# Linear attention, a rank-32 mixing MLP and a gated MLP: PSUM banks given out by reader, a backward decay scan, another order at the loop's seam, and one Block for both parts

## The chip, the cores and the metric

The kernel runs on one core of one Trainium2 chip. The metric is the device time of one execution in microseconds. The kernel before takes 839.85 us, the median of three runs (838.29 to 839.89). The profiled execution took 840.14 us, of which the trace covers a span of 838.4 us.

The engines are named as in the profile: PE is TensorE's matmuls, PEld its weight loads, DVE is VectorE, ACT is ScalarE, POOL is GpSimd, and SP is SyncE, which here issues most of the DMAs. A q behind an engine's name stands for its sequencer (branches, semaphores, DMA issues).

## The reference

Three blocks follow on each other, for 4 batches, sequence 768, model width 384 (8 heads of 48).

```python
f = 1.0 / (1.0 + np.exp(-f_logit))                       # decay, per element of k
for t in range(S):                                       # [B,H,D,D] state
    state = f[:, :, t, :, None] * state + np.einsum('bhd,bhe->bhde', k[:, :, t], v[:, :, t])
    y[:, :, t] = np.einsum('bhd,bhde->bhe', q[:, :, t], state)
...
h = x.transpose(0, 2, 1) @ U @ V                         # over the sequence, rank 32
u = x + h.transpose(0, 2, 1)
x2 = u + np.maximum(u @ w_ch1, 0.0) @ w_ch2              # 384 -> 1536 -> 384
...
h = gelu_tanh(x2 @ w_in)                                 # 384 -> 1024
u, v = h[..., :512], h[..., 512:]
v_s = einsum('ts,bsd->btd', w_sg, layernorm(v) * g_ln) + b_sg
out = x2 + (u * v_s) @ w_out                             # 512 -> 384
```

## The kernel before, in words

**Attention.** The recurrence is worked in chunks of 128 rows, six to a batch. A *unit* is one chunk of one pair of heads (112 rows of the transposed layout: two heads at 48 rows in windows of 64); there are four pairs, so 24 units s = 0 to 23 in a batch. For each unit TensorE transposes f, q and k into the tile ps_t (`transpose_unit`, L664); VectorE's `decays` makes the running product of f (the scan of L494), kd = k x scan (L497), the reciprocal of the scan (L499) and qd = q x that reciprocal (L501); ScalarE's `heads_apart` (L354) writes the two heads of kd apart. TensorE's `scores_unit` then makes two 128x128 score blocks (L689) and transposes kd (L691); VectorE's `mask` (L506) multiplies the scores by a causal mask on their way to SBUF, while ScalarE copies the transposed kd to SBUF (L399, kd_rows). `y_unit` adds the state's part (L703) and the masked scores' part (L707) into y and makes the update of the state (L710). After the fourth unit of a chunk, VectorE's `end_chunk` updates the smallest decay (`decay_min`, L514) and the state (L526, L531), and ScalarE evacuates y (x_raw, L409). The next chunk's work on TensorE passes `chunk_read`, which waits for both. Outside the alone stage it stands in `scores_unit`, as scores and y lie in the two banks of one tile ps_s.

**Order of stages.** Each engine's program is written out by hand; nothing is planned by a scheduler, and waits are on semaphores.
1. `attention_alone(0)`: batch 0's attention. In one turn TensorE runs scores of a unit, y of the unit before, a few filler matmuls (`keep_busy`, L647) and the transposes of the unit after. Meanwhile ScalarE and POOL split the weights into high and low parts (L36, L322) and POOL computes gates of f (L300).
2. A loop of three turns, `body(b + 1, b)`: the attention of the next batch beside the first MLP of this one. The MLP is cut into items: one "mix" (x @ U, twelve matmuls on L618, then L624/L626 with V), six "uT", and bundles of nine matmuls (L42 to L44: three products of high and low parts). A slot s of the body runs transposes, an item, scores of unit s-1, another item, y of unit s-1; slot 0 holds the mix and slot 24 closes the last unit. VectorE has the same slots.
3. `body(None, 3)`: the last batch's MLP alone.
4. `gated_mlp`, in a Block of its own, then two further parts that run only where the flag (made from `decay_min`) is set: a general attention and both MLP parts again. They stand in Blocks of their own, and every engine asks the flag with an If in each of the three (L1406). The data here never set it.

Each Block ends with a barrier over all engines (L870 and the like).

## Time and profile before

| what | value |
|---|---|
| median of three runs | 839.85 us (838.29 to 839.89) |
| profiled execution | 840.14 us |
| its span in the trace | 838.4 us |
| PE busy | 789.8 us (94%), 4951 matmul records |
| DVE busy | 466.4 us (56%) |
| ACT busy | 279.2 us (33%) |
| POOL busy | 149.1 us (18%) |
| alone attention | 0 to 84.2 us |
| three loop bodies | 84.2 to 475.5 us |
| last MLP body | 475.5 to 560.3 us |
| gated MLP | 560.3 to 824.2 us |
| after the last matmul's result | 824.2 to 838.4 us |

A busy share of 94% is a mean over stages that differ, so the stages are read one by one. A row of a timeline gives the start in the span, the time of one or a few like instructions, the engine, the line and the tiles (out<-in); behind it in brackets stands how long the engine was idle before and what released it. The row of PEclk on the page is the clock granted to TensorE in tenths of 2.4 GHz; half of it, 0.50 in the windows, is 1.2 GHz.

### The profile page before, as it was taken

Reading aid. Unit: us, or ns where it says so; the run is one execution under the profiler, and the core shown is the slowest. Engines: PE = TensorE matmul, PEld = TensorE weight load, DVE = VectorE, ACT = ScalarE, POOL = GpSimd, SP = SyncE. Lnnn points to the kernel's source line nnn. Section 1 sums busy time; section 2 is a strip of 40 time slices with the busy share of each in tenths; the row PEclk is TensorE's granted clock in tenths of the full one; section 3 lists DMA queues with packets and bytes.
Section 4 is the critical chain, followed back from the end, with each engine's and each line's share of the span. In section 5 each row is a group of like instructions: output and inputs, shape, how many; then the busy total and the mean of one; then the engine's idle time right before and its main releaser. Section 6 shows DMA issues by size and latency. Waiting matters only on the chain. (4 is left out here: it accounts for less than half of the span.)

```text
span 838.4 us, 13367 instructions
## 1 busy us (share of the span) xinstructions
PE 789.8 (94%) x4951; PEld 762.2 (91%) x4951; DVE 466.4 (56%) x960; ACT 279.2 (33%) x654; POOL 149.1 (18%) x132
## 2 busy tenths in 40 slices
PE   8878999999899999899999999989999999999992
PEld 7777999999799999899999999989998998998992
DVE  6986676775566776477677341227625535435330
ACT  3554442332342242343243230306324214214210
POOL 2554110000100000100000001214503503503200
PEclk9986999999999999999999999999999999999997
DMA  9857222322322222222200012024012002000001
GB/s 137 163 145 108 39 39 39 67 38 39 68 39 39 49 56 39 69 37 40 39 29 1 30 57 76 29 89 142 25 38 76 1 31 83 1 29 29 1 20 44
DMA packets 116031, 44.40 MB, mean 53 GB/s; under 512 B 102128, under 2 KB 113392, under 8 KB 115952
## 3 DMA queue, kind: packets, MB, share of 16 engines
q1 hardware_dynamic: 112752, 38.65, 23.6%
q10 hardware_dynamic: 3200, 4.72, 1.6%
q8 instruction: 48, 0.79, 0.4%
q14 instruction: 31, 0.25, 0.1%
HBM read 33.92 MB, written 9.44 MB: 52 GB/s over the span
## 5 line engine op out<-in xcount | busy, mean ns | idle before, releaser
L42 PE MATMUL ps_m<-uT_h,w_h 128*128 128x384 f32 x288 | 103.4, 359 | 0.0
L42 PE MATMUL ps_m<-hid_h,w_h 128*128 128x384 f32 x288 | 102.1, 354 | 0.0
L43 PE MATMUL ps_m<-uT_l,w_h 128*128 128x384 f32 x288 | 97.0, 337 | 0.0
L44 PE MATMUL ps_m<-uT_h,w_l 128*128 128x384 f32 x288 | 96.9, 337 | 0.0
L43 PE MATMUL ps_m<-hid_l,w_h 128*128 128x384 f32 x288 | 96.5, 335 | 0.0
L44 PE MATMUL ps_m<-hid_h,w_l 128*128 128x384 f32 x288 | 96.5, 335 | 0.0
L36 ACT ACTIVATE hid_h<-ps_m 128x384 fp32r<-128x384 f32 x96 | 47.2, 492 | 143.4 <-PE ps_m L44 143.4
L474 DVE SCALAR_TENSOR_TENSOR hid_l<-ps_m,hid_h 128x384 fp32r<-128x384 f32 x96 | 53.5, 557 | 69.7 <-ACT hid_h L36 69.0
L499 DVE RECIPROCAL decay<-scan 112x128 f32<-112x128 f32 x96 | 90.5, 943 | 0.0
L354 ACT ACTIVATE kd_apart<-kd 48x128 f32<-48x128 f32 x192 | 59.0, 307 | 41.3 <-DVE kd L497 37.7
L42 PE MATMUL psum<-w_sgT_h,vn_h 128*128 128x384 f32 x192 | 64.2, 334 | 0.0
L43 PE MATMUL psum<-w_sgT_l,vn_h 128*128 128x384 f32 x192 | 64.1, 334 | 0.0
L44 PE MATMUL psum<-w_sgT_h,vn_l 128*128 128x384 f32 x192 | 64.1, 334 | 0.0
L707 PE MATMUL ps_s<-raw,scores 128*128 128x48 f32 x384 | 57.2, 273 | 4.0 <-DVE scores L506 4.0
L707 PEld LDWEIGHTS ps_s<-raw,scores 128*128 128x128 f32 x384 | 54.1, 201 | 4.9 <-DVE scores L506 4.9
L304 POOL TENSOR_TENSOR x_l<-x_raw,x_h 128x384 fp32r<-128x384 f32 x24 | 24.4, 1018 | 190.9 <-ACT x_h L36 190.8
L399 ACT ACTIVATE kd_rows<-ps_u 128x112 f32<-128x112 f32 x72 | 19.1, 265 | 113.8 <-PE ps_u L691 112.2
L1160 DVE SCALAR_TENSOR_TENSOR spatial<-psum,gain,bias 128x384 f32<-128x384 f32 x32 | 19.7, 616 | 64.2 <-PE psum L44 64.2
L43 PEld LDWEIGHTS ps_m<-uT_l,w_h 128*128 128x128 f32 x288 | 54.8, 190 | 0.0
L42 PEld LDWEIGHTS ps_m<-uT_h,w_h 128*128 128x128 f32 x288 | 54.5, 189 | 0.1
L44 PEld LDWEIGHTS ps_m<-uT_h,w_l 128*128 128x128 f32 x288 | 54.4, 189 | 0.0
L43 PEld LDWEIGHTS ps_m<-hid_l,w_h 128*128 128x128 f32 x288 | 54.4, 189 | 0.0
(153 smaller groups left out, 1767.4 us busy)
## 6 DMA issues: line engine op xcount, KB each, us to landing
raw<-f_logit_dram SPq DMA_DIRECT2D x24, 192.0 KB, 3.2
raw<-q_dram SPq DMA_DIRECT2D x24, 192.0 KB, 4.0
raw<-k_dram SPq DMA_DIRECT2D x24, 192.0 KB, 4.6
raw<-v_dram SPq DMA_DIRECT2D x24, 192.0 KB, 4.8
raw_weights<-moe_w_ch_dram SPq DMA_DIRECT2D x8, 576.0 KB, 4.2
x_dram<-stage ACTq DMA_DIRECT2D x8, 576.0 KB, 3.1
out_dram<-o_sb SPq DMA_DIRECT2D x24, 192.0 KB, 1.9
x_a<-x_dram SPq DMA_DIRECT2D x2, 1152.0 KB, 6.4
```

The costliest lines, as they stand in the source:

```text
L36: return nc.scalar.activation(out, src, func)
L42: nc.tensor.matmul(out, lh, rh, start=start, stop=False)
L43: nc.tensor.matmul(out, lh, rl, start=False, stop=False)
L44: return nc.tensor.matmul(out, ll, rh, start=False, stop=stop)
L304: nc.gpsimd.tensor_tensor(xs[1][:, c, :], x_raw[:, c, :], xs[0][:, c, :].bitcast(F32), ALU.subtract)\
L354: nc.scalar.activation(kd_apart[rows, s % 2, r, :], kd[rows, s % 3, :], ACT.Copy)\
L399: nc.scalar.activation(kd_rows[:, (s - 1) % 2, :], kd_rows_bank(alone), ACT.Copy)\
L474: nc.vector.scalar_tensor_tensor(out=hid[1][:, i, :], in0=src, scalar=0.0, in1=hid[0][:, i, :].bitcast(F32), op0=ALU.max, op1=ALU.subtract ...
L499: nc.vector.reciprocal(dec, scan[:, :]).then_inc(decay_done, 1)
L707: mm = nc.tensor.matmul(ps_y[:, col:col + D], scores[:, s % 2, r, :], head_cols(c % RING, 2 * hp + r), start=c == 0, stop=c == 0 or r == 1)
L1160: nc.vector.scalar_tensor_tensor(out=spatial[:, i % 2, :], in0=src[:, 0:NT], scalar=gain[:, tile:tile + 1], in1=bias[:, cols], op0=ALU.mul ...
```

## The change

Four things are changed; the matmuls that compute are the same in number and size, and so are the loads and stores.

**Banks by reader.** Scores and the transposed kd of a unit go to one bank, 128 + 128 + 112 columns side by side, and one multiplication with a three-part mask (ones over the kd part) moves all 368 columns to SBUF. ScalarE's copy of kd is gone. y has a bank of its own (ps_y), and `chunk_read` stands in `y_unit` in every stage. In the alone stage, scores alternate between two banks.

**Backward scan.** The reciprocal of the whole scan is gone. Instead, the reciprocal of the scan's last column is taken, and a second scan runs backward over f: after[t] is the product of f from t+1 on. Then qd = after x last_decay x q, one operation with two multiplications.

```diff
-                nc.vector.reciprocal(dec, scan[:, :]).then_inc(decay_done, 1)
+                nc.vector.reciprocal(last, scan[:, P - 1:P]).then_inc(decay_done, 1)
+                nc.vector.tensor_tensor_scan(backwards(after[:, 0:P - 1]), backwards(ps_t[0:ROWS, 1:P]),
+                                             cap[:, 0:P - 1], 1.0, ALU.mult, ALU.min).then_inc(after_done, 1)
+                dve.wait_ge(after_done, n + 1)
                 dve.wait_ge(decay_done, n + 1)
-                nc.vector.tensor_tensor(qd[:, s % 3, :], ps_t[0:ROWS, P:2 * P], dec, ALU.mult)\
+                nc.vector.scalar_tensor_tensor(out=qd[:, s % 3, :], in0=after[:, :], scalar=last,
+                                               in1=ps_t[0:ROWS, P:2 * P], op0=ALU.mult, op1=ALU.mult)\
                     .then_inc(qk_done, 1)
...
+        def backwards(x):
+            (step, n) = x.ap[-1]
+            return bass.AP(x.tensor, x.offset + step * (n - 1), [x.ap[0], [-step, n]])
...
-                nc.vector.tensor_tensor(scores[:, s % 2, :, :], scores_banks(alone), mask2, ALU.mult)\
-                    .then_inc(mask_done, 1)
+                nc.vector.tensor_tensor(masked[:, s % 2, :], scores_bank(s, alone)[:, 0:2 * P + ROWS], mask3[:, :],
+                                        ALU.mult).then_inc(mask_done, 1)
...
-                if alone and s:
+                if alone and s >= 2:
+                    pe.wait_ge(mask_done, n - 1)
+                elif not alone:
                     pe.wait_ge(mask_done, n)
-                    pe.wait_ge(kd_rows_done, n)
-                if not alone:
-                    chunk_read(a, s)
...
-                if alone:
-                    chunk_read(a, s, True)
+                chunk_read(a, s, alone)
                 pe.wait_ge(mask_done, n + 1)
-                pe.wait_ge(kd_rows_done, n + 1)
...
-                nc.vector.tensor_tensor(decay_min[:, :], decay_min[:, :], decay[:, c % 2, :, P - 1], ALU.min)\
+                nc.vector.tensor_tensor(decay_min[:, :], decay_min[:, :], last_decay[:, c % 2, :], ALU.min)\
```

VectorE's order in a slot of the loop, before and after; the plain rows from `hid_l` are the MLP's.

```order
L494 SCALAR_TENSOR_TENSOR scan<-ps_t,cap 112x128 [waits qk_done,kd_done,transposed]
L497 TENSOR_TENSOR kd<-ps_t,scan 112x128 [waits scan_done]
L499 RECIPROCAL decay<-scan 112x128
L501 TENSOR_TENSOR qd<-ps_t,decay 112x128 [waits decay_done]
L472 REGISTER_ALU
L474 SCALAR_TENSOR_TENSOR hid_l<-ps_m,hid_h 128x384 [waits hi_done]
L506 TENSOR_TENSOR scores<-ps_s,causal 128x256 [waits scores_done]
```

In the changed kernel the same place reads as follows.

```order
L498 SCALAR_TENSOR_TENSOR scan<-ps_t,cap 112x128 [waits qk_done,kd_done,transposed]
L501 TENSOR_TENSOR kd<-ps_t,scan 112x128 [waits scan_done]
L503 RECIPROCAL last_decay<-scan 112x1
L504 SCALAR_TENSOR_TENSOR after<-ps_t,cap 112x127
L510 SCALAR_TENSOR_TENSOR qd<-after,last_decay,ps_t 112x128 [waits decay_done,after_done]
L476 REGISTER_ALU
L478 SCALAR_TENSOR_TENSOR hid_l<-ps_m,hid_h 128x384 [waits hi_done]
L516 TENSOR_TENSOR masked<-ps_s,mask 128x368 [waits scores_done]
```

One operation of 128 columns became one of a single column and one of 127, and the mask grew by 112 columns; nothing changed places.

**The seam of the loop bodies.** On TensorE the transposes of unit 0 come first in a body, ahead of the mix; those of unit 1 follow the nine transposes of x; y of unit 0 moves from slot 1 to slot 2; in slot 24 scores come before the first item and y between the two. VectorE and ScalarE follow that order. The second store of x2 of a body moves from ScalarE's queue to SyncE's, between the loads of the next turn.

```diff
-                    if s > 1 and a is not None and s < UNITS:
+                    if a is not None and s != 1 and s < UNITS:
                         transpose_unit(a, s)
+                    if a is not None and s == 2:
+                        y_unit(a, 0)
+                    if a is not None and s == UNITS:
+                        scores_unit(a, s - 1)
                     for item in before:
                         mlp(b, item)
-                    if s <= 1 and a is not None:
-                        transpose_unit(a, s)
                     if s == 0 and b is not None:
                         for ahead in share(1)[0:CT]:
                             transposed_x(ahead)
-                    if a is not None and s >= 1:
+                    if a is not None and s == 0:
+                        transpose_unit(a, 1)
+                    if a is not None and 1 <= s < UNITS:
                         scores_unit(a, s - 1)
+                    if a is not None and s == UNITS:
+                        y_unit(a, s - 1)
                     for item in after:
                         mlp(b, item)
-                    if a is not None and s >= 1:
+                    if a is not None and 2 <= s < UNITS:
                         y_unit(a, s - 1)
...
+        def store_x2(queue, b, th):
+            queue.wait_ge(x2_done, (b * TH + th + 1) * CT)
+            dst = x2_dram[bass.ds(b, 1), :, :, th * NT:(th + 1) * NT]
+            queue.dma_start(dst.rearrange("b c p t -> p (b c) t"), stage[:, :, :]).then_inc(stage_free, 16)
...
-                    with sp.Fori(1, B) as a:
                         for c in range(NC):
+                    load_chunk(1, c)
+                with sp.Fori(2, B) as a:
+                    for c in range(RING):
                             load_chunk(a, c)
+                    store_x2(sp, a - 2, 1)
+                    for c in range(RING, NC):
+                        load_chunk(a, c)
+                store_x2(sp, B - 2, 1)
```

TensorE at the start of a body before: the last two mix products with U, the transposes of unit 0, and the transposes of x.

```order
L618 MATMUL ps_m<-x_h,U 128x384 [waits x_lo]
L618 MATMUL ps_m<-x_l,U 128x384
L654 ISA
L656 ISA [waits gate_done]
L662 REGISTER_ALU [waits raw_in0]
L664 MATMUL ps_t<-ident,raw 112x128 [waits qk_done]
L664 MATMUL ps_t<-ident,raw 112x128 x2
L600 MATMUL ps_m<-ident,x_raw 128x128 x9
```

The changed body begins with these rows.

```order
L769 UNCONDITIONAL_BRANCH [waits stage_free]
L769 ISA
L666 ISA [waits gate_done]
L672 REGISTER_ALU [waits raw_in0]
L674 MATMUL ps_t<-ident,raw 112x128 [waits qk_done]
L674 MATMUL ps_t<-ident,raw 112x128 x2
L622 ISA
L626 ISA [waits x2_added]
L628 MATMUL ps_m<-x_h,U 128x384 [waits x_lo]
```

The wait for the gate (gate_done) and the load (raw_in0) of the next batch now stands at the head of the body, ahead of the mix.

**One Block.** Both parts and the two flagged ones are written as functions for each engine and called one after the other in a single Block. One If on each engine, behind the gated part, holds all three flagged parts, with barriers (`meet`) inside it. The gated part takes PSUM banks 0 to 3 first, and TensorE waits for the whole of x2 (`first_part_done`) at its first use of bank 4; ScalarE and POOL wait for it at the gated part's start, SyncE ahead of the w_out loads.

```diff
+        def if_flagged(engine):
+            engine.wait_ge(common["flag_ready"], 1)
+            return engine.If(engine.value_load(common["flag"][0:1, 0:1]) > 0)
+        with nc.Block() as block:
+            @block.sync
+            def _(sp):
+                attention_part["sync"](sp)
+                gated_part["sync"](sp)
+                with if_flagged(sp):
+                    meet(sp, 1)
+                    general_part["sync"](sp)
+                    meet(sp, 2)
+                    attention_again["sync"](sp)
+                    gated_again["sync"](sp)
...
-            start = (GROUPS - len(kinds)) % BANKS if first else par * GROUPS
+            start = (2 * GROUPS - len(kinds)) % BANKS if first else (1 - par) * GROUPS
...
+                    if first and bank == FIRST_BANKS_OF_X2:
+                        pe.wait_ge(first_part_done, ALL_X2)
```

TensorE's rows at the boundary of the two parts before, with the branch out of the one Block and into the other:

```order
L44 MATMUL ps_m<-hid_h,w_l 128x384
L56 UNCONDITIONAL_BRANCH
L1181 UNCONDITIONAL_BRANCH [waits barrier_Pool_Activation_PE_DVE_SP_release]
L42 MATMUL psum<-w_in_h,x_a_h 128x512 [waits w2_x2_lo,w2_w_lo]
L43 MATMUL psum<-w_in_l,x_a_h 128x512
```

And in the changed kernel:

```order
L42 MATMUL ps_m<-hid_h,w_h 128x384
L43 MATMUL ps_m<-hid_l,w_h 128x384
L44 MATMUL ps_m<-hid_h,w_l 128x384
L42 MATMUL psum<-w_in_h,x_a_h 128x512 [waits w2_x2_lo,w2_w_lo]
L43 MATMUL psum<-w_in_l,x_a_h 128x512
```

The two branches and the wait for the barrier between them are gone; the wait for x2_done stands twelve groups of three matmuls later.

## Rows read from the trace of the kernel before

**Rows 1.** The page: the granted clock of TensorE in 40 slices.

```profile
PEclk9986999999999999999999999999999999999997
```

**Rows 2.** Windows: us, busy of PE, PEld, DVE, ACT, POOL (x), PEclk, DMA, GB/s.

```profile
0.00:84.20 84.20, 69.30 (x475) 64.31 (x476) 64.46 (x149) 40.73 (x100) 34.46 (x31) 0.85 0.82 138
84.20:475.50 391.30, 375.03 (x2526) 364.15 (x2525) 257.11 (x559) 132.12 (x363) 33.15 (x36) 0.99 0.25 41
...
561.30:564.70 3.40, 3.40 (x9) 2.63 (x8) 0.37 (x1) 0.72 (x2) 0.00 (x0) 0.50 1.01 305
...
49.29:56.12 6.83, 6.03 (x30) 6.02 (x29) 4.44 (x11) 3.56 (x10) 3.41 (x2) 0.50 0.69 178
```

**Rows 3.** Waits of PE from 0 to 84 us: us in total, times, longest.

```profile
PE ps_m L689 <- DVE scores L506: 6.4, 12, 0.8
PE ps_s L703 <- issue: 5.8, 4, 1.8
```

**Rows 4.** Groups of VectorE from 0 to 84.2 us: busy us, mean ns | idle before.

```profile
L499 DVE RECIPROCAL decay<-scan 112x128 f32<-112x128 f32 x24 | 22.6, 942 | 0.0
L506 DVE TENSOR_TENSOR scores<-ps_m,causal 128x256 f32<-128x256 f32 x24 | 9.9, 413 | 1.8 <-PE ps_m L691 1.8
...
L501 DVE TENSOR_TENSOR qd<-ps_m,decay 112x128 f32<-112x128 f32 x12 | 3.5, 291 | 0.4
```

**Rows 5.** Timeline of VectorE, 42.5 to 51 us.

```profile
42.60 0.41 DVE L494 TENSOR_TENSOR_SCAN scan<-ps_m,cap 112x128 f32<-112x128 f32 x1
...
44.77 1.28 DVE L514 TENSOR_TENSOR decay_min<-decay_min,decay 112x4 f32<-112x4 f32 x1
```

**Rows 6.** Timeline of PE, 42.5 to 60 us.

```profile
47.67 0.43 PE L703 MATMUL ps_s<-state,qd 112*128 112x96 f32 x2 [1.79 <-issue]
...
50.13 1.20 PE L689 MATMUL ps_m<-qd,kd_apart 112*128 112x128 f32 x4 [0.80 <-DVE scores L506]
...
57.02 0.61 PE L689 MATMUL ps_m<-qd,kd_apart 112*128 112x128 f32 x4
...
58.66 0.49 PE L664 MATMUL ps_t<-ident,raw 128*112 128x128 f32 x3
```

**Rows 7.** Waits of PE from 84 to 560 us.

```profile
PE ps_s L689 <- DVE state L531: 6.7, 12, 0.6
PE ps_s L707 <- DVE scores L506: 4.0, 3, 1.7
...
PE ps_t L664 <- DVE qd L501: 1.9, 3, 0.6
```

**Rows 8.** Waits of PEld from 84 to 560 us.

```profile
PEld ps_s L689 <- DVE state L531: 10.5, 12, 0.9
PEld ps_s L703 <- DVE scores L506: 5.0, 15, 0.7
```

**Rows 9.** Timeline of all engines in a slot of the first body, 136.9 to 139 us.

```profile
137.29 0.42 DVE L506 TENSOR_TENSOR scores<-ps_s,causal 128x256 f32<-128x256 f32 x1 [0.17 <-PE ps_u L691]
...
138.87 0.35 PE L707 MATMUL ps_s<-raw,scores 128*128 128x48 f32 x2
```

**Rows 10.** Timeline at the first seam, 83 to 90 us: POOL's gates.

```profile
86.25 1.62 POOL L300 TENSOR_TENSOR raw<-raw,one 128x384 f32<-128x384 f32 x2
```

**Rows 11.** Line 583 on VectorE's sequencer, 344 to 350 us: the loop's jump back.

```profile
L583 DVEq COMPARE_BRANCH  x1: 63/63/63, 345.8 to 345.8; - x1
L583 DVEq FUSED_REGOPS  x1: 63/63/63, 349.0 to 349.0; - x1
```

**Rows 12.** Timeline of PE at the boundary of the parts, 555 to 562 us.

```profile
560.33 0.47 PE L42 MATMUL psum<-w_in_h,x_a_h 128*128 128x512 f32 x1 [2.23 <-PEq L56]
```

**Rows 13.** Line 870, barriers: ns min/median/max, first and last start in us.

```profile
L870 SPq EVENT_SEMAPHORE  x2: 17/17/17, 826.5 to 838.4; - x2
```

**Rows 14.** Line 1406, the Ifs: ns min/median/max, first and last start in us.

```profile
L1406 SPq COMPARE_BRANCH  x3: 45/50/50, 827.1 to 833.4; - x3
...
L1406 PEldq COMPARE_BRANCH  x3: 342/4403/4486, 827.2 to 833.6; - x3
```

More of the change, by code:

```diff
@@ L2 @@
 from concourse import mybir
-from contextlib import ExitStack, nullcontext
+from contextlib import ExitStack
 F32 = mybir.dt.float32
@@ L82, in attention_and_first_mlp @@
         scan = sb("scan", [ROWS, P])
-        decay = sb("decay", [ROWS, 2, HP, P])
+        after = sb("after", [ROWS, P])
+        last_decay = sb("last_decay", [ROWS, 2, HP])
         qd = sb("qd", [ROWS, 3, P])
@@ L328, in body, with scalar @@
                     lo_of_x(a, NC - 1)
[L329 to L341 removed]
+            if given_x is None:
+                constants()
+                body(0, True)
+                with pool.Fori(1, B) as a:
+                    body(a, False)
+            else:
+                body(None, True)
+            later["lo_of_weights"](pool)
+            later["lo_of_x2"](pool)
+        def scalar(act):
             def exp(a, c):
@@ L389, in body @@
                     if b is not None and s == FIRST_HALF_DONE + 2:
-                        store_x2(b, 0)
+                        store_x2(act, b, 0)
                     before, after = halves(s) if b is not None else ([], [])
+                    if a is not None and not alone and s == 0:
+                        heads_apart(a, s)
                     for item in before:
@@ L488, in decays @@
                 ps_t = transpose_bank(s, alone)
-                dec = decay[:, c % 2, hp, :]
+                last = last_decay[:, c % 2, hp:hp + 1]
                 dve.wait_ge(transposed, n + 1)
@@ new lines, in sync, with scalar @@
+            sp.wait_ge(set_up, 1)
+            load(0)
+            with sp.Fori(0, PAIRS - 1) as n:
+                store(n)
+                load(n + 1)
+            store(PAIRS - 1)
+        def scalar(act):
+            with act.Fori(0, PAIRS) as n:
+                act.wait_ge(rows_in, (n + 1) * 8 * 16)
+                g = rows[:, :, 2, :]
+                nc.scalar.activation(g, g, ACT.Exp, scale=-1.0).then_inc(exp_done, 1)
+                act.wait_ge(y_done, (n + 1) * D + 1)
+                nc.scalar.activation(y_rows[:, :, :].rearrange("p (a c) e -> p a (c e)", a=2),
+                                     ps_y[:, :, 0:HALF * 2 * D], ACT.Copy).then_inc(y_taken, 1)
@@ new lines, in tensor @@
+        def tensor(pe):
+            pe.wait_ge(set_up_sum, 2)
+            pe.wait_ge(y_done, 1)
+            with pe.Fori(0, PAIRS) as n:
+                pe.wait_ge(exp_done, n + 1)
+                for j, tensor in enumerate((2, 0, 1)):
+                    if j:
+                        pe.wait_ge(taken, 3 * n + j)
+                    for c in range(NC):
+                        mm = nc.tensor.transpose(ps_a[0:ROWS, c // HALF, (c % HALF) * P:(c % HALF + 1) * P],
+                                                 rows[:, c, tensor, 0:ROWS], ident[:, :])
+                    mm.then_inc(transposed, 1)
+                with pe.Fori(0, D) as e:
+                    i = n * D + e
+                    pe.wait_ge(v_wide_done, i + 1)
+                    for c in range(NC):
+                        mm = nc.tensor.matmul(ps_a[0:ROWS, c // HALF, (c % HALF) * P:(c % HALF + 1) * P],
+                                              v_wide[:, c, 0:ROWS], ident[:, :], start=True, stop=True)
+                    mm.then_inc(v_rows_done, 1)
+                    pe.wait_ge(weighted_done, i + 1)
+                    for c in range(NC):
+                        cols = ps_y[:, c // HALF, (c % HALF) * 2 * D:(c % HALF + 1) * 2 * D]
+                        out = cols.rearrange("p (r e) -> p r e", e=D)[:, :, bass.ds(e, 1)]
+                        mm = nc.tensor.matmul(out, weighted[:, c * P:(c + 1) * P], head_sum[:, :],
+                                              start=True, stop=True)
+                    mm.then_inc(y_done, 1)
```

946 lines of the change are left out of this document (456 added, 490 removed).

## The prediction

> **What bounds the kernel now.** I read the page first: the row of the granted clock has eights and a six in its first slices and nines almost everywhere after [rows 1]. Then the span cut into stages [rows 2]. In the alone-attention stage (0 to 84.2) TensorE is busy 69.30 of 84.20 us at a mean clock of 0.85; in the three loop bodies (84.2 to 475.5) it is busy 375.03 of 391.30 us at 0.99. So the bodies are bound by TensorE with 16.3 us of holes, the first stage by a ring of VectorE and TensorE, and from there to 824.2 it is full but for one hole, after which 14.2 us of tail hold no matmul at all. The change touches only holes, the clock and that tail; it removes no matmul that computes. So every term below is a hole that closes or opens. All sums are made against the profiled execution, 840.14 us, whose span is 838.4 and which has 1.74 us around the span; it stands 0.29 us above the median of 839.85.
>
> **A. One If instead of three skipped ones: -9.** SyncE is through with its last store just before 826.5, and the barriers run from there to 838.4 [rows 13]. In between every engine goes three times through loading the flag, a branch and a barrier; TensorE's branch took 342, 4403 and 4486 ns, while SyncE's took 45 to 50 [rows 14]. So the 838.4 - 826.5 = 11.9 us are 9.2 of TensorE's three branches and 2.7 of loads and barriers. After the change one pass stays. TensorE, ScalarE and VectorE reach it when their own work is done, which is 824.2 or before, so their slow branch (4.4 us as TensorE's dearest) ends near 824.2 + 0.3 (load) + 4.4 = 828.9 beside SyncE's wait for the store. Then one barrier of some 0.3. The end lies near 829.2, so 9.2 us less; I take 9, bounds 6 (each branch dearer by 3 since it jumps further) and 11 (no branch slow).
> The row shows SyncE's branches at 45 to 50 ns, TensorE's at 4.4 us, all taken over bodies that are skipped [rows 14]. The Trainium skill (Runtime: NRT & Kernel Launch, Instruction fetch mechanics) says that a taken branch whose target lies outside the window already fetched must wait for a DMA to bring the target's page. By that rule the one long If, which joins three bodies, speaks against the change: SyncE jumps further than in any of the three. By TensorE's price SyncE would end at 826.5 + 0.3 + 4.4 + 0.3 = 831.5, and the gain would be 6.9.
>
> **B. No barrier between the two parts: -3.9.** The first gated matmul starts at 560.33, after 2.23 us in which TensorE waited for its own sequencer's branch [rows 12]. Then the clock stands at 0.50 for 3.40 us, fully busy [rows 2]: half of that, 1.7 us, is lost. After the change the gated matmuls follow directly in TensorE's program, and the banks 0 to 3 that they take first are free of the first part's last users, so both terms go: 2.2 + 1.7. What could be late next is the wait for all of x2 at bank 4, but 36 gated matmuls stand ahead of it. Bounds 2.2 (the clock falls anyhow) and 4.2.
>
> **C. Ends of chunks in the loop bodies: -10.5.** Scores of the next chunk's first pair wrote the tile ps_s, whose second bank also holds y, so they waited for the state and the evacuation of x: 6.7 us on matmuls in 12 waits, 10.5 us on weight loads [rows 7, 8]. Now scores have a bank of their own with transposed kd, and y waits instead, one MLP item of nine matmuls later in program order; such an item lies between the mask at 137.29 and y at 138.87 [rows 9]. Each wait was at most 0.6 us on the matmul and 0.9 on the load, so that item covers it. Beside it 5.0 us of loads in 15 waits on the mask ahead of y [rows 8]; the mask no longer follows ScalarE's copy of kd rows as well, but it gets longer by 112 columns: from 112x128 in 0.291 us to 128x256 in 0.413 [rows 4] is 0.95 ns a column, so +0.11 us. I let these 5.0 stand, for the longer mask and the shorter unit on VectorE nearly cancel. I take the 10.5 of the loads, as the matmul row counts only what is left after the queue has run dry; bounds 6.7 and 12.5.
>
> **D. Seams of the second and third bodies: -3.** y(0) waited for the mask, 4.0 us in 3 seams, the longest 1.7 [rows 7]. Now the transposes of pair 0 come first in the body, decays(0) ahead of the mix on VectorE, and y(0) one slot later, behind scores' mask by several us; 4.0 less one third for the first seam (term E) is 3.3 for both seams (1.7 and 1.6). Against it: VectorE's jump back, issued at 345.8, lets the next body's first instruction run at 349.0 [rows 11], and decays(0), some 1.6 us, now stand ahead of the mix, which TensorE waits for: up to 1.2 us a seam. Before, the pair's transposes waited for that same decay work at s=1, which costs 0.6 at each seam (the wait for qd) [rows 7]; that goes too. 3.3 + 1.2 - 2.4 = 2.1, and one clock fall at such a seam, worth 1.7 if it goes, at half a chance: 3 in all. Bounds 0 and 6.6.
>
> **E. First seam: +1.** TensorE's first instruction in the body is now the transposes of pair 0, which need the gate of the next batch; POOL starts that at 86.25 and has two gates in 1.62 us [rows 10]. The mix matmuls, which filled that time before, stand behind. So TensorE is idle from 84.2 to the end of the first gate, 86.25 + 0.81, or 2.9 us, while the waits of pair 0 (0.6 for its qd and 0.7 for its mask) and the 1 us by which its decays start earlier come back: 0.6, and 1 with a little for a low clock. Bounds -0.5 and +3.5 (nothing comes back and the clock stays low).
>
> **F. Alone attention: -10.** Per pair VectorE starts its scan at 42.60 and is through at 44.77, 2.17 us [rows 5]. The 0.942 reciprocal [rows 4] becomes a reciprocal of one column (not in the trace; I take 0.1, between nothing and the 0.29 of a plain multiplication on 128 columns [rows 4]) and a backward scan of 127 columns. Backward is not in the trace: the forward scan on the same tile took 0.41 [rows 5], the reciprocal of that size 0.942; I take 0.42, as it is the same instruction, and keep 0.94. The multiplication with a third operand I price as the plain one, 0.291, the mask +0.11. So 2.17 - 0.94 + 0.1 + 0.42 + 0.11 = 1.86 us. TensorE's turn is 57.02 to the end of its transposes at 58.66 + 0.49, of which the next turn overlaps about 0.1: 2.0 us with no wait in it [rows 6]: it becomes the bound. What goes are waits of scores for the mask, 6.4 us in 12 [rows 3], since scores and masks now alternate between two banks: the plain difference of 2.17 and 2.0 over some 17 pairs at full clock (a mean of 0.85 [rows 2] leaves 70% of the 24 there) is 2.9, the row is 6.4; I take 5. The waits at the ends of chunks stay, 5.8 us in 4 [rows 3]: the state needs y of the last pair first, and a decay_min that took 1.28 us there [rows 5].
> Second, the clock. It stands at 0.50 in stretches like 49.29 to 56.12 [rows 2], where four scores matmuls take 1.20 us; the stretch follows on TensorE idle for 1.79 at 47.67 and 0.80 at 50.13 [rows 6]. A mean of 0.85 over 84.2 us [rows 2] means that 12.6 us of full-speed time are withheld. With the smaller holes gone the falls get fewer or shorter, but the 1.79 stays; I take 5 of the 12.6. Together -10; bounds -2 (waits move, clock as before) and -17.
>
> **Sum.** -9 - 3.9 - 10.5 - 3 + 1 - 10 = -35.4, so 840.1 - 35.4 = 804.7; I say 805. ScalarE's lost kd copies, the store of x2 moved from ScalarE's queue to SyncE's (behind the chunk loads that are needed a chunk later), and the waits for the first part on ScalarE, POOL and SyncE at the gated part cost nothing: each engine idles there until TensorE delivers. If the store on SyncE held back loads, gates would be late at the third chunk of a body, a 2 us hole twice, which the range holds.
>
> **Rivals.**
> - The clock in the first stage falls as often and as long as before: the 1.79 us waits that stand before the falls remain [rows 6]. F is then -5, and 810 comes out; 22%.
> - The clock falls vanish there, since only one hole per chunk is left of five: F is -5 - 12 = -17, time 798; 12%.
> - SyncE's branch waits for its target, 2.3 us later than under A: 807; 5%. Against it: 45 to 50 ns in all three [rows 14].
> - Slower: the backward scan is far dearer than the reciprocal it replaces. A mask now ends at 137.29 + 0.42, and y that needs it starts at 138.87 [rows 9]: 1.15 us of slack. VectorE's unit becomes longer than that slack when the scan takes 0.94 - 0.1 - 0.11 + 1.15, about 1.9 us. From there each further 0.1 us stalls TensorE in 72 pairs, 7 us. In the first stage the unit then stands above 2.17 by the scan's time less 0.73, in 17 pairs. At 2.5 us it is 0.6 x 72 = 43 for the bodies and 1.8 x 17 = 30 for the first stage, against 25 that the other terms give: 888 us. It turns slower than before from about 2.0 us on, far above both bounds; 3%.
> - The change does not do what it says: TensorE still waits at chunk ends as y takes over the wait from scores. C is then -3 and the time 812. The item between makes it unlikely; 6%.
>
> **Chances and range.** The forecast, all terms near the middle, holds 796 to 814 by its own bounds, 52%. Others as given. What a measurement of this kernel can tell from no change is about 0.2% (1.7 us). Faster by more 0.95, within it 0.02, slower 0.03. The range for 8 in 10 takes in 798 and 812 and, beyond them, about half of what the bounds of A and F leave: 790 to 819.
>
> **What would show it.** A: the last branch of SyncE is followed within 3 us by the end. B: no idle on TensorE between the last hid matmul and the first gated one, and no 0.50 after it. C: the wait of scores on state is gone from the list, and no wait of y of like size replaces it. D: no wait of y(0) on the mask; a wait of the V matmuls on the mix of about 1 us. E: a hole of 3 us at 84 minus what F gave. F: reciprocal rows gone, a second scan of about 0.42, unit near 2.0, and half-clock stretches shorter than 6.8 us. The forecast is wrong if the backward scan is above 1 us, if the clock falls at the first seam and stays, or if the tail after the last store is still over 6 us.

## The result and the profile after

The changed kernel takes 825.57 us (median of four runs, 823.08 to 829.33) against 839.07 us before (median of four, one more than the three above; 838.01 to 839.89): a ratio of 0.9844, 95% interval 0.9802 to 0.9885. Forecast were 805 us, 790 to 819. So it is faster, as was forecast and by more than the noise, but by 13.5 us and not by 35, and the time lies outside the range: the prediction was wrong.

The trace below is of the slowest of the four runs, 829.33 us with a span of 827.5. The page of it, with the rows that answer to [rows 1]:

```profile
span 827.5 us, 13319 instructions
PE 791.6 (96%) x4951; PEld 772.2 (93%) x4951; DVE 441.4 (53%) x1057; ACT 256.9 (31%) x558; POOL 149.9 (18%) x132
PEclk9885899999899999999999999999999999999999
```

VectorE is busy 25 us less, ScalarE 22 us less, and the clock's last slice is a nine, as the tail is short. But the first slices of the clock are lower than before, not higher.

To see where the forecast's 35 us went, I cut the span of both kernels, and of those below, at the same events: the start of ScalarE's evacuation of batch 0's last y (end of the alone stage); VectorE's scans of unit 4 and unit 23 in each loop body; the end of ScalarE's last evacuation. The last column is the time in the alone stage at half clock. All is from the profiled run of each kernel, in us.

| kernel | alone stage | first seam | 3 x units 4 to 23 | 2nd, 3rd seam | last MLP and gated MLP | tail | half clock, alone |
|---|---|---|---|---|---|---|---|
| before | 84.2 | 20.9 | 289.3 | 36.0, 33.7 | 360.3 | 14.2 | 24.6 |
| changed | 83.4 | 23.4 | 287.0 | 37.0, 35.4 | 356.5 | 4.9 | 34.1 |
| mask_first | 78.6 | 23.4 | 276.8 | 36.9, 35.5 | 356.5 | 4.2 | 20.5 |
| old_seam | 78.3 | 20.1 | 286.9 | 33.8, 34.0 | 356.3 | 3.8 | 17.1 |
| t0_late | 83.3 | 20.7 | 287.1 | 36.1, 35.5 | 356.5 | 3.6 | 34.1 |
| old_scan | 83.0 | 23.3 | 297.2 | 36.0, 35.9 | 356.5 | 3.7 | 20.5 |
| pool_pieces | 70.6 | 23.0 | 287.0 | 36.7, 37.1 | 356.5 | 3.8 | 3.4 |
| in_psum | 73.1 | 23.9 | 287.3 | 35.4, 34.1 | 356.5 | 5.3 | 13.6 |
| seam_mask | 77.4 | 20.1 | 276.7 | 33.9, 33.7 | 356.3 | 4.1 | 13.6 |
| best | 69.4 | 21.2 | 276.8 | 32.5, 32.3 | 356.3 | 3.6 | 2.5 |

Of the 10.9 us between the two spans, the tail gives 9.3 and the boundary of the parts 3.8, as forecast. Everything else together takes 2.2 back: -0.8 for the alone stage, +2.5 and +2.7 for the seams, -2.2 for the bodies between them.

**The tail.** The If and the last barrier, with time in ns and first and last start in us as in [rows 13, 14]:

```profile
L1437 PEldq COMPARE_BRANCH  x1: 3333/3333/3333, 819.6 to 819.6; - x1
...
L1437 SPq TENSOR_LOAD <-flag x1: 461/461/461, 826.3 to 826.3; - x1
L1437 SPq COMPARE_BRANCH  x1: 50/50/50, 826.8 to 826.8; - x1
```

The store that SyncE waits for before it reads the flag, from the timeline:

```profile
822.61 0.33 SPq L1000 DMA_DIRECT2D out_dram<-o_sb  x1
```

TensorE's slow branch comes once, 3.3 us from 819.6, and is over at 822.9, before SyncE has waited for the last store. That store goes out at 822.61, and SyncE reads the flag at 826.3. So the 4.9 us of the tail are 3.7 for the store and 1.2 for the flag, the branch and the barrier; TensorE's branch is in none of it. SyncE's branch took 50 ns and the span ends 0.7 us after it, so the 4.4 us that the rival put on its longer jump are not seen here.

**The boundary of the parts.** TensorE's timeline, against [rows 12]:

```profile
560.22 0.33 PE L44 MATMUL ps_m<-hid_h,w_l 128*128 128x384 f32 x1
560.40 0.39 PE L42 MATMUL psum<-w_in_h,x_a_h 128*128 128x512 f32 x1
```

The first gated matmul follows at once, and no stretch at 0.50 comes after it.

**Chunk ends in the bodies.** TensorE's waits from 82 to 560 us (total, times, longest), against [rows 7]:

```profile
PE ps_y L711 <- DVE masked L516: 7.3, 12, 1.0
PE ps_t L674 <- DVE qd L510: 5.9, 2, 3.3
PE ps_t L674 <- POOL raw L315: 4.8, 3, 3.2
```

The wait of scores on the state, 6.7 us in 12, is gone, and a wait of y on the mask, 7.3 us in 12, stands in its place. The second row was 1.9 us in three waits before [rows 7], and the third is new; both belong to the seams.

VectorE's timeline at one chunk end of the first body, from the state to the mask of the next chunk's first unit:

```profile
130.73 0.74 DVE L536 TENSOR_TENSOR state<-ps_u,state 48x192 f32<-48x192 f32 x2 [1.96 <-PE ps_u L718]
131.50 1.46 DVE L541 TENSOR_TENSOR state<-state,last_decay 48x192 f32<-48x192 f32 x2
132.99 0.42 DVE L498 TENSOR_TENSOR_SCAN scan<-ps_t,cap 112x128 f32<-112x128 f32 x1
...
133.72 0.40 DVE L504 TENSOR_TENSOR_SCAN after<-ps_t,cap 112x127 f32<-112x127 f32 x1
134.16 0.35 DVE L510 SCALAR_TENSOR_TENSOR qd<-after,last_decay,ps_t 112x128 f32<-112x128 f32 x1
134.42 0.54 DVE L516 TENSOR_TENSOR masked<-ps_s,mask 128x368 f32<-128x368 f32 x1
```

VectorE is not idle for a moment from y's end to the mask: the state (2.3 us), then the decays of the *second* unit (1.4 us), then the mask of the *first*, on which y waits. TensorE's y at 135.11 had waited 0.48 us for it. The backward scan of 127 columns takes 0.40 us; I had priced it at 0.42.

**The alone stage.** The whole stage (columns as in [rows 2]), and TensorE's waits in it, against [rows 3]; L699 are scores, L711 is y on the state:

```profile
0.00:83.40 83.40, 72.07 (x474) 69.76 (x474) 60.48 (x174) 34.53 (x76) 34.89 (x31) 0.80 0.81 139
```

```profile
PE ps_y L711 <- issue: 5.6, 2, 3.0
PE ps_m L711 <- issue: 1.7, 2, 1.4
PE ps_m L699 <- issue: 1.1, 1, 1.1
PE ps_m L711 <- DVE state L541: 0.4, 1, 0.4
```

The 6.4 us in which scores waited for the mask have gone but for 1.1, and TensorE's holes shrank from 14.9 us (84.20 - 69.30) to 11.3. But the mean clock fell from 0.85 to 0.80, so the same matmuls took longer, and the waits at chunk ends grew. VectorE, POOL and TensorE around two chunk ends, each from its own timeline, against [rows 5, 6]:

```profile
30.28 3.46 DVE L541 TENSOR_TENSOR state<-state,last_decay 48x192 f32<-48x192 f32 x2
...
57.14 1.92 DVE L524 TENSOR_TENSOR decay_min<-decay_min,last_decay 112x4 f32<-112x4 f32 x1
```

```profile
29.84 2.62 POOL L337 TENSOR_TENSOR w_l<-raw_weights,w_h 128x1152 fp32r<-128x1152 f32 x1 [3.30 <-ACT w_h L36]
...
56.40 2.64 POOL L337 TENSOR_TENSOR w_l<-raw_weights,w_h 128x1152 fp32r<-128x1152 f32 x1 [0.86 <-ACT w_h L36]
```

```profile
33.83 0.71 PE L711 MATMUL ps_y<-state,qd 112*128 112x96 f32 x2 [2.67 <-issue]
...
60.68 0.71 PE L711 MATMUL ps_y<-state,qd 112*128 112x96 f32 x2 [2.95 <-issue]
```

Two state operations that take 0.84 us at 59.74 took 3.46, and decay_min, 0.15 at most other chunk ends, took 1.92: from 57.14 to 59.06, and POOL's operation ran from 56.40 to 59.04. The trace of before has the same: the decay_min of 1.28 us [rows 5] ended at 46.05, and this operation of POOL at 46.03.

```profile
43.40 2.63 POOL L322 TENSOR_TENSOR w_l<-raw_weights,w_h 128x1152 fp32r<-128x1152 f32 x1 [2.17 <-ACT w_h L36]
```

In the changed kernel TensorE then waits 2.67 and 2.95 us, longer than the 1.79 of before. The clock falls to 0.50 around both waits and stays there long, though TensorE is busy for 12.94 of 13.65 and 19.90 of 20.48 us (columns as in [rows 2]):

```profile
33.12:46.77 13.65, 12.94 (x62) 12.97 (x62) 8.29 (x26) 5.31 (x11) 6.44 (x4) 0.50 0.43 102
60.42:80.90 20.48, 19.90 (x93) 19.59 (x94) 13.62 (x42) 8.20 (x17) 8.02 (x4) 0.50 0.75 133
```

**The seams.** TensorE and VectorE at the first seam (86.50) and the second:

```profile
86.50 0.88 PE L674 MATMUL ps_t<-ident,raw 128*112 128x128 f32 x3 [3.19 <-POOL raw L315]
...
221.77 0.89 PE L674 MATMUL ps_t<-ident,raw 128*112 128x128 f32 x3 [3.31 <-DVE qd L510]
```

```profile
215.32 0.15 DVE L524 TENSOR_TENSOR decay_min<-decay_min,last_decay 112x4 f32<-112x4 f32 x1
220.19 0.42 DVE L498 TENSOR_TENSOR_SCAN scan<-ps_t,cap 112x128 f32<-112x128 f32 x1 [4.71 <-issue]
```

At the first seam TensorE waits for the gate, as worked out (2.9 forecast, 3.19 measured), and the clock is at 0.50 for 6.8 us around the end of that wait, from 84.3 to 91.1. At the second, VectorE jumps back after 215.4 and starts at 220.19; TensorE waits 3.31 us for its qd, and again the clock halves.

### The profile page after: what moved, and what is told of

Same layout as the page of the kernel before. It is cut to its first block, busy times and chain, and to the rows that moved or that the text cites. A ratio compares the mean times of both kernels' runs of the same rounds, so it can differ in the third digit from the quotient of the medians.

```text
span 827.5 us, 13319 instructions
## 1 busy us (share of the span) xinstructions
PE 791.6 (96%) x4951; PEld 772.2 (93%) x4951; DVE 441.4 (53%) x1057; ACT 256.9 (31%) x558; POOL 149.9 (18%) x132
## 3 DMA queue, kind: packets, MB, share of 16 engines
q10 hardware_dynamic: 2000, 2.95, 1.0%
## 4 chain that ended last, share of the span: by engine, by line
PE 86%; DVE 7%; issue 4%; DMA 1%; ACT 1%; POOL 0%; DVEq 0%; SPq 0%; POOLq 0%; ACTq 0%
PE ps_m L42 11%; PE ps_m L44 11%; PE ps_m L43 11%; PE psum L42 10%; PE psum L44 10%; PE psum L43 10%; PE ps_y L715 4%; PE ps_s L699 4%; PE ps_t L674 3%; PE ps_u L718 2%; PE ps_y L711 2%; DVE state L541 2%; PE psum L1252 1%; DVE scan L498 1%; DVE state L536 1%
## 5 line engine op out<-in xcount | busy, mean ns | idle before, releaser
L498 DVE TENSOR_TENSOR_SCAN scan<-ps_t,cap 112x128 f32<-112x128 f32 x84 | 35.5, 422 | 45.9 <-PE ps_t L674 34.1
L315 POOL TENSOR_TENSOR raw<-raw,one 128x384 f32<-128x384 f32 x24 | 19.7, 827 | 192.1 <-ACT raw L358 192.1
L699 PE MATMUL ps_s<-qd,kd_apart 112*128 112x128 f32 x336 | 54.5, 286 | 0.0
L42 PEld LDWEIGHTS ps_m<-hid_h,w_h 128*128 128x128 f32 x288 | 54.2, 188 | 0.0
L674 PE MATMUL ps_t<-ident,raw 128*112 128x128 f32 x252 | 43.7, 284 | 10.9 <-DVE qd L510 5.9
L44 PEld LDWEIGHTS ps_m<-hid_h,w_l 128*128 128x128 f32 x288 | 54.0, 188 | 0.0
```

Of the source, the lines that this page charges most:

```text
L42: nc.tensor.matmul(out, lh, rh, start=start, stop=False)
L44: return nc.tensor.matmul(out, ll, rh, start=False, stop=stop)
L315: nc.gpsimd.tensor_tensor(g, g, ones, ALU.add).then_inc(gate_done, 1)
L498: nc.vector.tensor_tensor_scan(scan[:, :], ps_t[0:ROWS, 0:P], cap[:, :], 1.0, ALU.mult, ALU.min).then_inc(scan_done, 1)
L674: mm = nc.tensor.transpose(ps_t[0:ROWS, j * P:(j + 1) * P], pair_window(c % RING, tensor, hp), ident[:, :])
L699: nc.tensor.matmul(bank[:, r * P:(r + 1) * P], kd_apart[:, s % 2, r, :], qd[:, s % 3, :], start=True, stop=True)
```

## The experiments

All are the changed kernel with an edit. Theory: the change left three things on the path, VectorE's chain at chunk ends, its late start (and POOL's gate) at the seams, and POOL's hold on VectorE in the alone stage. Rivals stand in the expectations.

**mask_first**: the mask of a chunk's first unit ahead of the next decays.

```diff
+                    early = s > 1 and s % HP == 1
+                    if a is not None and early:
+                        mask(a, s - 1)
                     if a is not None and s != 1 and s < UNITS:
                         decays(a, s)
...
-                    if a is not None and 1 <= s < UNITS:
+                    if a is not None and 1 <= s < UNITS and not early:
                         mask(a, s - 1)
```

> The changed kernel, but in the loop bodies VectorE masks the first unit of each chunk ahead of the next unit's decays instead of behind them. Theory (VectorE's chain bounds the chunk end): end_chunk 2.2 us, decays 1.4 us and the mask stand in a row between y of the last unit and y of the next chunk's first, so y waits for the mask (7.3 us in 12 waits). With the mask first, 1.4 us leave that chain, the waits of y on the mask go, the period of a chunk falls from 20.29 to about 19.6 us, and 15 chunk ends give 8 to 10 us: about 816 us. Rival (y waits for the state, not for the mask's place): the chain still holds the state, the chunk period stays at 20.2 or above, the time within 1.5 us of the changed kernel's 825.6.

Measured: 814.49 us (808.67 to 818.04), ratio to before 0.9696 (0.9640 to 0.9752). Nineteen units of a body took 92.25 us in place of 95.67, in all three bodies: -10.3 us. VectorE's timeline at the same chunk end:

```profile
126.74 1.46 DVE L541 TENSOR_TENSOR state<-state,last_decay 48x192 f32<-48x192 f32 x2
128.30 0.54 DVE L516 TENSOR_TENSOR masked<-ps_s,mask 128x368 f32<-128x368 f32 x1
128.76 0.41 DVE L498 TENSOR_TENSOR_SCAN scan<-ps_t,cap 112x128 f32<-112x128 f32 x1
```

The mask follows the state at once, and the row of y waiting for the mask has left TensorE's list of waits in the bodies. VectorE's chain is the bound of the chunk end; the theory holds with its size. The 10.5 us of term C were there to be had, by another edit than the change's.

**old_scan**: the reciprocal of the whole scan back in the place of the backward scan.

```diff
-                nc.vector.tensor_tensor_scan(backwards(after[:, 0:P - 1]), backwards(ps_t[0:ROWS, 1:P]),
-                                             cap[:, 0:P - 1], 1.0, ALU.mult, ALU.min).then_inc(after_done, 1)
...
+                nc.vector.reciprocal(after[:, :], scan[:, :]).then_inc(after_done, 1)
...
-                nc.vector.scalar_tensor_tensor(out=qd[:, s % 3, :], in0=after[:, :], scalar=last,
-                                               in1=ps_t[0:ROWS, P:2 * P], op0=ALU.mult, op1=ALU.mult)\
+                nc.vector.tensor_tensor(qd[:, s % 3, :], ps_t[0:ROWS, P:2 * P], after[:, :], ALU.mult)\
```

> The changed kernel with the reciprocal of the whole scan (112x128, 0.94 us) in the place of the backward scan (0.40 us); the reciprocal of the last column stays as well. Theory (VectorE's chain bounds the chunk ends, and the unit of VectorE the alone stage only where the clock is full): 0.5 us more in each of 15 chunk ends of the bodies, chunk period 20.8 us, and 0.2 us in some 14 units of the alone stage: +8 to +10 us, about 834 us. Rival (TensorE is the bound everywhere, and the backward scan hides): within 2 us of 825.6.

Measured: 839.29 us (836.9 to 842.52), ratio 0.9999 (0.9981 to 1.0018). Undoing this one part takes back the whole gain. In the spans the bodies are 10.2 us longer. The alone stage is not (83.0 against 83.4), but it had 20.5 us of half clock against 34.1; at the same 20.5, mask_first, whose alone stage has the backward scan, took 78.6. TensorE's waits in the loop, 83 to 480 us:

```profile
PE ps_y L709 <- DVE masked L514: 13.8, 15, 1.5
```

That is 7.3 in the changed kernel. So the backward scan is worth most in the bodies' chunk ends, where I had priced it at nothing, and some 4 us in the alone stage at equal clock; without it, the bodies are slower than before the change (297.2 against 289.3), where the longer mask and the second reciprocal stand in VectorE's chain; which of the two costs more was not measured apart. The median rose by more than the spans (13.7 against 8.1, and 8 to 10 expected), since the profiled run of the changed kernel was its slowest and that of old_scan one of its faster ones.

**old_seam**: the order at the seam as before, on three engines (the diff of the seam in the section on the change, taken back, with VectorE's and ScalarE's counterpart).

> The changed kernel with the order at the loop's seam as before the change (mix first, transposes of unit 0 after it, y of unit 0 in slot 1), on TensorE, VectorE and ScalarE; all else stays. Theory (the new order costs time, since VectorE's jump back of 4.6 us and the gate of the next batch now stand ahead of TensorE's first work): the idle stretches of 3.19 us at the first seam and 3.31 us at the second and the half-clock stretches behind them go, the old waits of y(0) on the mask (1.6 us a seam) come back; the three seams together are 4 to 6 us shorter, about 820 us. Rival (the new order gains what it was thought to gain and the loss has another cause): 2 to 4 us longer, 828 us.

Measured: 815.64 us (814.44 to 821.51), ratio 0.9736 (0.9691 to 0.9781): better than the changed kernel by 10. The seams fall from 23.4, 37.0 and 35.4 us to 20.1, 33.8 and 34.0, together 7.9. VectorE's jump back is as long as in the changed kernel (206.4 to 211.0 us, and 335.8 to 340.6), but TensorE has the mix to do meanwhile. What it waits for most at the seams now is the mix and the mask of y(0), and for less:

```profile
PE ps_m L630 <- DVE mix L485: 2.7, 3, 1.4
PE ps_y L711 <- DVE masked L514: 2.3, 3, 0.8
```

The theory holds, at more than its size. The new order was a loss at all three seams.

**t0_late**: on TensorE alone, the transposes of unit 0 behind the mix.

```diff
-                    if a is not None and s != 1 and s < UNITS:
+                    if a is not None and s > 1 and s < UNITS:
                         transpose_unit(a, s)
...
                     for item in before:
                         mlp(b, item)
+                    if a is not None and s == 0:
+                        transpose_unit(a, 0)
```

> The changed kernel, but TensorE's transposes of unit 0 stand behind the mix as before the change; VectorE's and ScalarE's new order, the transposes of unit 1 and y(0) in slot 2 stay. Theory (two separate losses: at the first seam TensorE's first work waits for the gate, at the other two the transposes of unit 1 wait for VectorE, which is late by its jump back): the first seam falls from 23.36 to about 20.5 us, the other two stay at 36 to 37 and 35 to 37 us: about 822 us. Rival (one loss, the place of unit 0's transposes): the other two fall to 34 as well, 818 us.

Measured: 824.33 us (821.28 to 827.59), ratio 0.9816 (0.9781 to 0.9850). The first seam falls from 23.4 to 20.7, the other two stay at 36.1 and 35.5. So there are two losses: the gate at the first seam, VectorE's late start at the others. The median alone, 1.2 us below the changed kernel's, would not show it; the seams in the traces do.

**pool_pieces**: POOL's 128x1152 subtractions cut into three of 128x384.

```diff
...
+                for i in range(n):
+                    ins = nc.gpsimd.tensor_tensor(lo[:, i, :], src[:, i, :], hi[:, i, :], ALU.subtract)
...
```

> The changed kernel, but POOL's subtraction of 128x1152 for a weight's low part (2.63 us) is cut into three of 128x384. Theory (POOL's long operation holds up VectorE's operations that read two operands from SBUF): the two state operations that took 3.46 us and the decay_min of 1.92 us in the alone stage come down to 1.0 and 1.2 us or less, TensorE's waits of 2.67 and 2.95 us at chunk ends to about 1.5 us, and the half-clock stretches that follow them get shorter; the alone stage falls from 83.3 to about 76 us, the time to 817 to 821. Rival (chunk ends are as long as they are by VectorE's own chain, and the clock falls there whatever POOL does): the stage stays within 2 us of 83.3.

Measured: 822.81 us (816.32 to 828.59), ratio 0.9823 (0.9778 to 0.9868), an interval that takes in the changed kernel's 0.9844, so the time shows no gain. The profiled run, its fastest, has an alone stage of 70.6 us with 3.4 us of half clock, but the other three are 5 to 12 us longer. The group of state operations still takes more than twice its time, as each operation now waits for one piece, with the next piece right behind:

```profile
L549 DVE TENSOR_TENSOR state<-state,last_decay 48x192 f32<-48x192 f32 x8 | 6.2, 774 | 0.2
```

The mean was 911 ns in the changed kernel. This edit shortens the hold and does not take it away, and the waits for the state, expected at about 1.5 us, still reach 2.5 (8 to 84 us):

```profile
PE ps_m L719 <- issue: 3.6, 2, 2.5
PE ps_y L719 <- issue: 3.1, 2, 2.0
```

**in_psum**: no state operation reads two operands from SBUF, and decay_min, which does, comes behind them.

```diff
-                            nc.vector.tensor_tensor(state[rows, :, cols], upd[rows, :, cols], state[rows, :, cols],
+                            nc.vector.tensor_tensor(upd[rows, :, cols], upd[rows, :, cols], state[rows, :, cols],
                                                     ALU.add).then_inc(state_added, 1)
...
-                        nc.vector.tensor_tensor(state[rows, :, cols], (state if c else upd)[rows, :, cols],
+                        nc.vector.tensor_tensor(state[rows, :, cols], upd[rows, :, cols],
                                                 last[rows], ALU.mult).then_inc(state_done, 1)
+                dve.wait_ge(min_done, a * NC + c + 1)
+                nc.vector.tensor_tensor(decay_min[:, :], decay_min[:, :], last_decay[:, c % 2, :], ALU.min)\
...
```

> The changed kernel, but at a chunk's end the sum of state and update is written to the update's PSUM tile and multiplied from there, so that no state operation reads two operands from SBUF, and decay_min (which does) comes behind them. Theory (a VectorE operation with two SBUF operands waits until the POOL operation that runs beside it is over): the multiplications take 0.35 us each wherever POOL is, TensorE's waits at chunk ends in the alone stage fall from up to 2.95 to at most 1.3 us, half-clock time in that stage falls from 34 (17 to 20 in other runs of the same stage) to under 12 us, and the stage from 83.3 or 78.5 to about 74; in the bodies the chunk of 19 units goes from 95.67 to about 93 us as the chain is 0.7 us shorter; 811 to 815 us in all. Rival (the long operations are slow by something else, or the clock falls there anyhow): the stage stays at 78 to 83 and the time above 821.

Measured: 813.56 us (811.93 to 817.27), ratio 0.9681 (0.9656 to 0.9706). VectorE's groups from 8 to 84 us:

```profile
L541 DVE TENSOR_TENSOR decay_min<-decay_min,last_decay 112x4 f32<-112x4 f32 x6 | 3.6, 602 | 1.1 <-PE ps_m L715 1.0
L538 DVE TENSOR_TENSOR state<-ps_u,last_decay 48x192 f32<-48x192 f32 x10 | 3.5, 354 | 0.3
```

The multiplications take 354 ns each, with POOL's 2.63 us operations still beside them; decay_min, which still reads two operands from SBUF, is still held. TensorE's longest wait for the state in the stage is 0.8 us, and the stage takes 73.1 us. The hold is shown. The half clock in the stage missed what was expected (13.6 us, under 12 expected), and so did the bodies (95.8 us for 19 units, about 93 expected). There decay_min, now behind the state, takes 485 ns on average in the place of 153, the chain up to the mask got only 0.2 us shorter (3.50 against 3.69), and y waited for the mask for 6.9 us in 15 waits in place of 7.3 in 12.

**seam_mask** and **best**: the old seam order with the mask first, and both with in_psum's edit.

> The changed kernel with two of the earlier edits together: the old order at the seam, and the mask of a chunk's first unit ahead of the next decays. Theory (separate holes): the gains add up, 10.3 for the three bodies and 8 for the seams: 806 to 809 us. Rival (they close the same waits): no better than 813.

> The changed kernel with three edits: the old seam order, the mask of a chunk's first unit first, and the state's sum in PSUM with decay_min behind it. Theory: the bodies are already at TensorE's own pace with the mask first, so the third edit gains in the alone stage alone, which falls to about 74 us: 800 to 804 us. Rival (the alone stage is held by the clock and not by POOL): as the kernel with two edits, 806 to 809.

Measured: seam_mask 804.92 us (803.64 to 809.72; 806 to 809 expected), ratio 0.9602 (0.9569 to 0.9636); best 795.19 us (792.78 to 798.28, six runs), ratio 0.9472 (0.9445 to 0.9499). The gains of the first two add up: 20.7 against 11.1 + 9.9. The third adds 9.7, the most of it in the alone stage (69.4 against 77.4); I had expected 800 to 804. Part of what came on top belongs to no edit that I can name: the second and third seam are 1.4 us shorter each, VectorE's jump back took 3.4 to 3.7 us in best and 4.5 to 4.7 in seam_mask, and TensorE's wait for the mix fell from 2.6 us to 0.2. Clock and stages of best:

```profile
PEclk9998999999999999999999999999999999999999
```

```profile
0.00:69.40 69.40, 58.77 (x475) 55.44 (x476) 57.38 (x173) 34.38 (x75) 34.67 (x31) 0.98 0.97 165
69.40:449.50 380.10, 374.89 (x2558) 371.18 (x2557) 234.78 (x636) 117.59 (x297) 33.84 (x37) 0.99 0.26 44
```

The mean clock of the alone stage is 0.98, against 0.85 before [rows 2] and 0.80 in the changed kernel; the bodies have 5.2 us of holes against 16.3. The one stretch at half clock in best lasts 6.8 us from 66.9, and 2.5 us of it lie in the stage.

## Why the prediction was wrong, point by point

- **A, the tail: the size right, in part by luck.** -9 forecast, -9.3 measured (14.2 to 4.9 us). That two of the three passes go was right. But the forecast let TensorE's slow branch set the new end (824.2 + 0.3 + 4.4), and that branch was over at 822.9, 3.4 us before SyncE went on. What filled the 4.9 us was the last store: 3.7 us from issue to SyncE's next step, where before it took 2.3 to the barrier (824.2 to 826.5). In most of the other variants the tail is 3.6 to 4.2 us.
- **B, the boundary: right.** -3.9 forecast, -3.8 measured; the clock did not fall.
- **C, chunk ends: the step that failed first.** I took the wait for the state (10.5 us of loads) as the cost, and had it covered by the MLP item between scores and y. But y waits for the mask as well, and the mask stood on VectorE behind the state *and* the next unit's decays. I asked when the state comes, and never followed VectorE's program from there to the mask, although the section on the change puts both orders side by side. Measured -2.2 of 10.5, all of it the shorter unit (old_scan takes it back and more); mask_first gives the other 10.3. The rival that y takes over the wait from scores, to which I gave 6%, is what happened: it had 812 for its time since only this term fell in it. The sign that the prediction names for C, that no wait of y of like size comes in its place, did not hold.
- **D, seams of bodies 2 and 3: wrong sign.** -3 forecast, +2.7 measured. The jump back was priced at up to 1.2 us a seam, because I set it against decays(0) and the mix alone. It took 4.6 us in the place of 3.2, and TensorE's second set of transposes needs decays(0) to be done: 3.31 us of waiting and a clock at 0.50. Of that very wait, for qd, the prediction says that it goes (0.6 a seam); it grew to 5.9 us in two. The mix, ahead of it in the old order, was the cover, and I had taken it away at no price. The wait of y(0) on the mask did go. (In the working, "4.0 less one third" would be 2.7; the 3.3 that is used is the sum of the two waits named behind it, and is right.)
- **E, the first seam: right mechanism, low size.** +1 forecast, +2.5 measured, within its bounds; the half clock around the wait of 3.19 us fits the difference (t0_late gives 2.7 back).
- **F, the alone stage: one half right, the other wrong.** -10 forecast, -0.8 in the profiled run. The first half, 5 us for the waits of scores on the mask, came: they went from 6.4 us to 1.1. VectorE's unit was right (1.88 us between scans at full clock, 1.86 forecast), and the 5 us fit the 4 that old_scan shows at equal clock. The second half, 5 of the 12.6 us that the clock withholds, did not: the stage has 34.1 us at half clock in the place of 24.6, so some 17 us are withheld. And the waits at chunk ends, let stand at 5.8 us in 4, became 7.7 in 5. I had the 1.28 us of decay_min [rows 5] in the working as a constant and did not ask what held it. In the changed kernel VectorE met POOL's operation for longer, 2.4 us for one state operation, and the longest wait at a chunk end grew from 1.79 to 2.95; that this comes of the faster VectorE is likely, but was not shown. in_psum takes the stage to 73.1 and best to 69.4. The rival with 22%, that these waits and the clock stay as they are and 810 comes out, was nearer than the forecast; the clock did worse than it says. By the other runs' times, 3 to 6 us shorter than the profiled one, F was perhaps -4 to -7 in those: where the same stage's code ran unchanged in mask_first, old_seam, t0_late and seam_mask, it took 77.4 to 83.3 us with 13.6 to 34.1 us at half clock.

What makes the clock fall in this stage, and keeps it low, stays open. The length of the waits at chunk ends does not order the runs: best, with waits of at most 1.2 us, has 2.5 us of half clock, but in_psum, with at most 0.8, has 13.6, no less than seam_mask, whose alone stage is the changed kernel's own, and pool_pieces, with waits of up to 2.5, has only 3.4. In mask_first a wait of 2.52 us that ended at 46.6 was followed by no fall, and one as long that ended at 57.35 by 17.1 us at half clock. It varies from trace to trace at the same code of the stage too, so what in_psum's edit is worth in the clock cannot be read from one trace; the shorter state operations can.

## What to carry to other kernels

When a wait moves to another instruction, list all that this instruction waits for, and follow the program of the engine that makes the last of it: the bound is that engine's order, and one mask put ahead of one scan was worth as much as the whole PSUM rearrangement was meant to bring. An order at a loop's seam that puts a short, dependent step first takes away the long independent work that covered the slowest engine's jump back. And an operation whose time varies eightfold between two rows of the same form is held by something: find out by what before counting it as fixed.

## What the runs showed of the hardware that was not expected

- A VectorE operation with both operands in SBUF that starts while one of POOL's subtractions runs does not run beside it: where the two met so in the alone stage, in the traces of all ten kernels, it ended with POOL's operation or within 0.25 us of it (57.14 + 1.92 = 59.06 against 56.40 + 2.64 = 59.04). With one operand in PSUM the same operation takes 354 ns beside POOL. It is so at the chunk ends of the bodies too, before the change and after: the second multiplication of the state takes 1.07 us there in place of 0.35, since POOL's x_l (131.73 to 132.74) runs beside it. The Trainium skill (GPSIMD Engine Reference, Specifications) says that POOL's SBUF interface is shared with VectorE and that instructions with two SBUF inputs contend; the trace agrees, and shows the price to be POOL's whole remaining operation.
- VectorE's jump back in the loop took 3.2 to 3.5 us before (345.8 to 349.0 [rows 11]) and 4.2 to 4.8 in the changed kernel and all its variants but one (215.4 to 220.0). The loop is longer on that engine, 348 recorded instructions a turn against 300, but the length alone does not make it so: best has the same 348 and took 3.4 to 3.7 us. What does is open.
- A scan that runs backward costs about what a forward one does: 0.402 us for 127 columns, 0.422 forward for 128.
